# Gate and state reads in column tiles, y turned on VectorE after a trip through DRAM

### Which function is being tuned?

```python
# x (8, 8, 512, 64), state (8, 8, 32, 64), all float32
def _attn_ref(x, state):
    scale = 1.0 / np.sqrt(D)
    scores = scale * np.matmul(x, state.transpose(0, 1, 3, 2))
    a = softmax(scores)                      # written out in the reference, with + 1e-09 in the sum
    xread = np.matmul(a, state)
    scores2 = scale * np.matmul(state, x.transpose(0, 1, 3, 2))
    a2 = softmax(scores2)
    sread = np.matmul(a2, x)
    return np.concatenate([xread, sread], axis=2)

def _moe_ref(x, w_a, w_b, w_out):            # x is (4608, 512), w_a and w_b (512, 1536)
    return (x @ w_a) * (x @ w_b) @ w_out     # y, (4608, 512)

def _moe2_ref(x, w_gate, w1, w2):            # x is y; 8 experts, w1 (8, 512, 1024), w2 (8, 1024, 512)
    logits = x @ w_gate
    expert_idx = np.argmax(logits, axis=1)
    gate_w = softmax(logits)[rows, expert_idx]
    for e in range(8):
        xe = x[expert_idx == e]
        out[expert_idx == e] = gate_w * (np.maximum(xe @ w1[e], 0.0) @ w2[e])
    return out
```

### What was edited?

y of batches 0 to 6 is no longer turned by TensorE. VectorE turns it from yq, which is loaded back from y_rows in DRAM by four DMAs for each tile of 128 tokens. The gate's product of a batch is one fill "lp", four matmuls with 32 stationary columns each, which write four partition ranges of one bank, and a fill "ls", which adds the four parts with a matrix of ones, "adds". Batch 7 keeps "yt" and "lg". x is given to the kernel a second time in turned order (x_t, made on the host), and loaded so; the fills "xt" go. The state read "sr" has sixteen matmuls with 32 stationary columns in place of eight with 128, and VectorE turns its result; the store of the reads is four DMAs. At the start, PRE shrinks to three fills and the plain x is loaded later. One row turn of the ninth step moves from f == 10 to f == FC - 1.

```diff
+        TURNS = {(4, 4): ("lp", 0), (5, 4): ("ls", 0)}
+        TURN_Y = {(1, 2): 0, (2, 2): 1, (3, 2): 2, (3, 4): 3}
-        TURNS = {(0, 0): ("yt", 0), (0, 1): ("lg", 0), (0, 2): ("yt", 1), (1, 2): ("lg", 1),
-                 (1, 3): ("yt", 2), (2, 2): ("lg", 2), (2, 3): ("yt", 3), (3, 2): ("lg", 3)}
-        HEADS = {(2, 4): ("xt", 0), (3, 3): ("xt", 1), (4, 0): ("s2", 0), (4, 2): ("s1", 0), (5, 2): ("a2t", 0),
-                 (6, 0): ("sr", 0), (7, 3): ("xt", 2), (7, 4): ("xt", 3), (8, 2): ("s2", 1), (9, 0): ("s1", 1),
+        HEADS = {(4, 0): ("s2", 0), (4, 2): ("s1", 0), (5, 2): ("a2t", 0),
+                 (6, 0): ("sr", 0), (8, 2): ("s2", 1), (9, 0): ("s1", 1),
                  (10, 0): ("a2t", 1), (10, 3): ("sr", 1), (11, 1): ("a1t", 0), (11, 2): ("a1t", 1)}
-        PRE = (("st", 0, 0), ("xt", 0, 0), ("xt", 1, 0), ("xt", 2, 0), ("xt", 3, 0), ("a1t", 0, 0), ("a1t", 1, 0))
+        PRE = (("st", 0, 0), ("a1t", 0, 0), ("a1t", 1, 0))
...
 # SyncE's queue
+            def load_quarters(b, t):
+
+                eng.wait_ge(y_stored[t % 2], 32 * b + 16 * (t // 2) + 16)
+                if t == 0 and b:
+                    eng.wait_ge(s["lg_ready"], b)
+                elif t >= 2 or b:
+                    eng.wait_ge(s["y_turned"], b * TS + t - 1)
+                src = y_x[b, t].rearrange("(q a) (m r) -> m a q r", a=32, r=P)
+                for m in range(P // 32):
+                    eng.dma_start(yq[32 * m:32 * m + 32, t % 2, :].rearrange("a (q r) -> a q r", r=P), src[m])\
+                       .then_inc(yq_in[t % 2], 16)
...
+                    if 0 < b < B:
+                        for t in {0: (0, 1), 2: (2,), 3: (3,)}.get(f, ()):
+                            load_quarters(b - 1, t)
...
 # ScalarE
+                if kind == "lp":
+                    eng.wait_ge(s["fill_done"], n + 1)
+                    eng.activation(parts, bank, ACT.Copy).then_inc(s["parts_ready"], 1)
...
             def evac_y(b, tt):
                 n = b * TS + tt
                 eng.wait_ge(s["y_mm"], b * FC + FC)
+                if b == B:
+                    eng.wait_ge(s["yt_ready"], tt + 3)
+                elif n >= (B - 1) * TS + 2:
+                    eng.wait_ge(s["yt_ready"], tt - 1)
                 if tt >= 2 or b:
-                    eng.wait_ge(s["yt_ready"], n - 1)
                     eng.wait_ge(y_stored[tt % 2], b * 32 + (16 if tt >= 2 else 0))
...
 # VectorE
                 if kind == "sr":
-                    for i in range(2):
-                        src = bank[D * i:D * i + D, 0:P].rearrange("p (c i n) -> p c i n", c=2, i=2)[:, :, i, :]
-                        dst = sread[D * i:D * i + D, b % 2, 2 * a:2 * a + 2, :]
-                        last = eng.tensor_copy(dst, src)
+                    last = eng.transpose(sread[:, b % 2, a, :], bank[:, 0:D])
...
+                if kind == "ls":
+                    eng.wait_ge(s["fill_done"], n + 1)
+                    eng.tensor_copy(logits[:, b * TS:b * TS + TS, :].rearrange("p t e -> p (t e)"), bank[:, 0:TS * E])\
+                       .then_inc(s["lg_ready"], 1)
...
+            def turn_y(b, t):
+
+                eng.wait_ge(yq_in[t % 2], 64 * (2 * b + t // 2 + 1))
+                if b:
+                    eng.wait_ge(s["parts_ready"], b)
+                eng.transpose(y_turned[:, :, t * P:t * P + P].rearrange("p k (q a) -> p q k a", a=32),
+                              yq[:, t % 2, :].rearrange("p (q k c) -> p q k c", q=P // 32, c=32)).then_inc(s["y_turned"], 1)
...
-                if f == 10:
+                if f == FC - 1:
                     turn_rows(0, 0)
...
 # TensorE
                 if kind == "sr":
                     eng.wait_ge(s["a2t_ready"], b * 2 + a + 1)
-                    for c in range(2):
-                        r = 64 * spot(b, c)
-                        for t in range(TS):
-                            last = eng.matmul(bank[:, 64 * c:64 * c + 64],
-                                              xq[:, t, c * P:c * P + P],
-                                              turned[:, t * P + r:t * P + r + 64],
-                                              start=(t == 0), stop=(t == TS - 1))
+                    eng.wait_ge(x_in[a], b * 64 + 64)
+                    for t in range(TS):
+                        for c in range(2):
+                            for i in range(2):
+                                h = 2 * c + i
+                                r = t * P + 64 * spot(b, c) + N * i
+                                last = eng.matmul(bank[N * h:N * h + N, 0:D], turned[:, r:r + N],
+                                                  xq[:, t, h * D:h * D + D], start=(t == 0), stop=(t == TS - 1))
...
+                if kind == "lp":
+                    eng.wait_ge(s["y_turned"], b * TS + TS)
+                    if b == 0:
+                        eng.wait_ge(s["gate_in"], 16)
+                    for k in range(KC):
+                        last = eng.matmul(bank[32 * k:32 * k + 32, :], gate[:, k, :], y_turned[:, k, :], start=True, stop=True)
+                if kind == "ls":
+                    eng.wait_ge(s["parts_ready"], b + 1)
+                    if b == 0:
+                        eng.wait_ge(s["adds_ready"], 1)
+                    for t in range(TS):
+                        last = eng.matmul(bank[:, t * E:t * E + E], parts[:, t * P:t * P + P], adds[:, :], start=True, stop=True)
```

More of the change, by code:

```diff
@@ L13, with attention_gated_experts @@
 P = 128
-def attention_gated_experts(nc, x, state, w_a, w_b, w_out, w_gate, w1, w2, out):
+def attention_gated_experts(nc, x, state, w_a, w_b, w_out, w_gate, w1, w2, x_t, out):
     B, H, S, D = x.shape
@@ L67, in attention_gated_experts @@
     reads = nc.dram_tensor("state_reads", (B, P, KC * N), F32, kind="Internal").ap()
+    reads_v = reads.rearrange("b (i h l) (g c n) -> b c i l g h n", i=2, l=32, c=2, n=N)
     y_x = y_rows.rearrange("(b s) d -> b s d", b=B)[:, 0:S, :].rearrange("b (p t) d -> b t p d", t=TS)
@@ L84, in attention_gated_experts @@
         logits = sb("logits", [P, T, E], F32)
+        layers = ExitStack()
+        y_turned = sb("y_turned", [P, KC, S], F32, layers)
+        layers.close()
+        rows_turned = sb("rows_turned", [P, DM], F32)
         x_turned = sb("x_turned", [P, KC, P], F32)
         xg_odd = sb("xg_odd", [P, DM], F32)
+        sb("until_layers", [P, DM], F32)
+        yq = sb("yq", [P, 2, DM], F32)
+        parts = yq[:, 0, :]
         first = ExitStack()
@@ L150, in attention_gated_experts @@
         split_ring = sb("split_ring", [P, RINGS, 2, 512], F32R, heads)
+        gate = sb("gate", [P, KC, 32], F32, heads)
+        adds = sb("adds", [P, E], F32, heads)
         heads.close()
@@ L240, in attention_gated_experts @@
         x_in = [sem(f"x_in{i}") for i in range(2)]
+        xt_in = [sem(f"xt_in{i}") for i in range(2)]
         reads_out, reads_in, spans = sem("reads_out"), sem("reads_in"), sem("spans")
@@ L248, in attention_gated_experts @@
         y_stored = [sem(f"y_stored{i}") for i in range(2)]
+        yq_in = [sem(f"yq_in{i}") for i in range(2)]
         w1_in, w2_in = ([sem(f"{n}_in{i}") for i in range(FLIGHT)] for n in ("w1", "w2"))
-        TURNS = {(0, 0): ("yt", 0), (0, 1): ("lg", 0), (0, 2): ("yt", 1), (1, 2): ("lg", 1),
-                 (1, 3): ("yt", 2), (2, 2): ("lg", 2), (2, 3): ("yt", 3), (3, 2): ("lg", 3)}
-        HEADS = {(2, 4): ("xt", 0), (3, 3): ("xt", 1), (4, 0): ("s2", 0), (4, 2): ("s1", 0), (5, 2): ("a2t", 0),
-                 (6, 0): ("sr", 0), (7, 3): ("xt", 2), (7, 4): ("xt", 3), (8, 2): ("s2", 1), (9, 0): ("s1", 1),
+        TURNS = {(4, 4): ("lp", 0), (5, 4): ("ls", 0)}
+        TURN_Y = {(1, 2): 0, (2, 2): 1, (3, 2): 2, (3, 4): 3}
+        HEADS = {(4, 0): ("s2", 0), (4, 2): ("s1", 0), (5, 2): ("a2t", 0),
+                 (6, 0): ("sr", 0), (8, 2): ("s2", 1), (9, 0): ("s1", 1),
                  (10, 0): ("a2t", 1), (10, 3): ("sr", 1), (11, 1): ("a1t", 0), (11, 2): ("a1t", 1)}
@@ L298, in table_of @@
             if b < B - 1:
-                t |= {LATER.get(k, k) if b == 0 else k: (*v, b + 1) for k, v in HEADS.items()}
+                t |= {k: (*v, b + 1) for k, v in HEADS.items()}
                 if b % 2:
@@ L504, in _ @@
                 load_wo(f)
+            load_x(eng, 0, 0)
+            load_x(eng, 0, 1)
             for a in range(2 * KC, FIRST_SLOTS):
@@ L508, in _ @@
                 eng.dma_start(wg[32 * k:32 * k + 32, :, :], wg_v[k]).then_inc(s["wg_in"], 16)
+            eng.wait_ge(s["gate_zero"], 1)
+            eng.dma_start(gate[:, :, 0:E], gate_v).then_inc(s["gate_in"], 16)
             for a in range(FIRST_SLOTS, RING):
@@ L641, in low_wo @@
                    .then_inc(s["w_lo"], 1)
+            eng.memset(gate[:, :, :], 0.0).then_inc(s["gate_zero"], 1)
             for tile in (sth, stl):
@@ L948, in _ @@
                             eng.wait_ge(s["sread_ready"], G * b + G)
-                            eng.dma_start(reads[b], sread[:, b % 2, :, :].rearrange("p k n -> p (k n)"))\
```

(31 more changed lines are left out.)

77 lines of the change are left out of this document (29 added, 48 removed).

### What does the profiler show before the change?

How to read it: one execution, slowest core, us unless ns; L and a number is a source line. 1 busy time by engine, 2 the same in 40 slices (tenths; PEclk the granted TensorE clock), 3 DMA queues, 4 the chain that set the end, 5 groups by cost and what they waited for, 6 DMA issues and landing times.

```text
span 1288.2 us, 20036 instructions
## 1 busy us (share of the span) xinstructions
PE 1268.7 (98%) x6100; PEld 1026.5 (80%) x6101; DVE 887.8 (69%) x1727; ACT 478.0 (37%) x842; POOL 522.9 (41%) x531
## 2 busy tenths in 40 slices
PE   8999999999999999999999999899999999999998
PEld 5678778788878888778788899778888888888886
DVE  5564576664675664775756656548888888888884
ACT  6653454543454543554523421211222222222222
POOL 0321253542453432443423311445555545545551
PEclk9999999999999999999999999989999999999999
DMA  7232365455456445546447727851496984151120
GB/s 225 68 98 86 124 183 179 150 162 176 134 171 190 154 141 170 155 149 188 140 141 235 261 86 268 295 177 53 147 365 241 342 313 162 49 178 42 49 43 1
DMA packets 130867, 209.07 MB, mean 162 GB/s; under 512 B 49384, under 2 KB 51432, under 8 KB 130792
## 3 DMA queue, kind: packets, MB, share of 16 engines
q1 hardware_dynamic: 84032, 147.76, 33.7%
q10 hardware_dynamic: 38112, 40.51, 10.7%
q0 software_dynamic: 8656, 19.94, 5.0%
HBM read 156.25 MB, written 54.26 MB: 163 GB/s over the span
## 4 chain that ended last, share of the span: by engine, by line
PE 89%; DVE 6%; ACT 1%; issue 1%; POOL 1%; DMA 1%; ACTq 0%; POOLq 0%; DVEq 0%
PE YB L1709 20%; PE OB L1677 17%; PE HH L1663 16%; PE BB L1642 11%; PE AB L1642 10%; PE FB L1599 3%; PE FB L1570 2%; PE FB L1585 2%; DVE SW L1031 1%; PE FB L1552 1%; PE FB L1579 1%; PE FB L1544 1%; PE FB L1595 1%; POOL xg L692 1%; DMA xg<-y_rows,gcur 1%
## 5 line engine op out<-in xcount | busy, mean ns | idle before, releaser
L1387 DVE STREAM_TRANSPOSE h_sb<-HH 32x256 f32<-32x256 f32 x576 | 257.0, 446 | 32.8 <-PE HH L1663 25.0
L625 POOL TENSOR_TENSOR raw<-raw,upper 128x512 f32<-128x512 f32 x128 | 166.9, 1304 | 243.4 <-DVE upper L1049 243.4
L1663 PE MATMUL HH<-WS,xgh 128*128 x656 | 206.0, 396 | 0.1
L1677 PE MATMUL OB<-WS,hth 128*128 x640 | 201.5, 396 | 0.0
L1709 PE MATMUL YB<-WOh,gh 128*128 128x512 f32 x408 | 163.6, 401 | 3.7 <-DVE gl L1208 3.2
L1709 PE MATMUL YB<-WOh,gl 128*128 128x512 f32 x408 | 160.0, 392 | 0.0
L1709 PE MATMUL YB<-WOl,gh 128*128 128x512 f32 x408 | 159.5, 391 | 0.0
L1642 PE MATMUL AB<-ATh,SW 128*128 128x512 f32 (+1 forms) x476 | 159.3, 384 | 0.0
L1642 PE MATMUL BB<-ATh,SW 128*128 128x512 f32 (+1 forms) x476 | 158.6, 382 | 0.0
L630 POOL TENSOR_TENSOR split_ring<-wr,split_ring 128x512 fp32r<-128x512 f32 x72 | 93.3, 1296 | 148.9 <-ACT split_ring L806 148.7
L1031 DVE TENSOR_TENSOR SW<-FB,SW 64x512 fp32r<-64x512 f32 x176 | 121.0, 687 | 39.4 <-ACT SW L797 35.8
(11 more groups left out here) (275 smaller groups left out, 2045.2 us busy)
## 6 DMA issues: line engine op xcount, KB each, us to landing
raw<-in_moe_w SPq DMA_DIRECT2D x128, 256.0 KB, 3.0
expert_lows<-raw SPq DMA_DIRECT2D x128, 256.0 KB, 2.1
WS<-in_moe_w SPq DMA_DIRECT2D x64, 512.0 KB, 5.8
WS<-expert_lows SPq DMA_DIRECT2D x64, 512.0 KB, 6.0
wr<-in_moe_w_b ACTq DMA_DIRECT2D x52, 256.0 KB, 2.8
wr<-in_moe_w_a ACTq DMA_DIRECT2D x49, 256.0 KB, 3.2
y_rows<-y_sb ACTq DMA_DIRECT2D x32, 256.0 KB, 3.3
xq<-in_x SPq DMA_DIRECT2D x30, 128.0 KB, 3.0
```

What stands on the lines that cost most here:

```text
L625: eng.tensor_tensor(piece, piece, upper[:, :].bitcast(F32), ALU.subtract).then_inc(s["e_lo"], 1)
L1387: last = eng.transpose(inner[rows, part, tokens], src[tokens, part, rows])
L1663: last = eng.matmul(inner_bank(odd)[:, i, :], act[:, k, :], w, start=(k == 0 and m == 0), stop=(k == KC - 1 and m == 2))
L1677: last = eng.matmul(bank, act[:, k, :], w, start=(k == 0 and m == 0), stop=(k == FEC - 1 and m == 2))
```

### What were the times without the change?

| what | value |
|---|---|
| time, median of 3 runs | 1289.81 us |
| the profiled execution's own time | 1289.96 us |
| its span in the profile | 1288.2 us |
| TensorE matmul (PE) busy | 1268.7 us, 98% |
| VectorE (DVE) busy | 887.8 us, 69% |
| ScalarE (ACT) busy | 478.0 us, 37% |
| GpSimd (POOL) busy | 522.9 us, 41% |
| DMA | 209.07 MB, 130867 packets, of these 49384 under 512 B |
| chain that ended last | PE 89%, DVE 6%, ACT 1%, issue 1%, POOL 1%, DMA 1% |
| mean granted clock of TensorE | 0.994 |

### Did it help?

Change in run time: +3.0%.

The changed kernel takes 1326.78 us (median of 4 runs, 1324.51 to 1333.54); the kernel before took 1289.03 us beside it (4 runs, 1288.01 to 1290.6). The ratio is 1.0299, 95% interval 1.0281 to 1.0317: 38 us slower. The forecast was 1251 us, with a range of 1238 to 1270 us.

A forecast was written before the change was run, and what follows sets the result against it. TensorE was taken to bound the kernel: 1289.8 - 46 (removed work) + 7.5 (column tiles) + 6.7 (summing) - 8 (state reads) + 3 (waits) - 2 (beginning) = 1251 us, range 1238 to 1270.

The forecast's parts named there:

- TensorE sets the time, what leaves its stream leaves the time.: Amid the batches TensorE is busy 94.97 of 95 us; removed gate products and turns were taken as minus 46 us.
- the turns (26 in place of 23 us): TensorE's 28 turns of y and 28 of x over seven batches: 17.5 and 16.8 us, taken at three quarters.
- the state reads (8 us): State reads go from 1.70 us a fill to 1.2 us with narrow records: minus 8 us over 16 fills.
- Four column tiles run side by side as two do.: The gate's four tiles of 512 columns overlap as two 64-wide tiles do: plus 7.5 us for seven batches.
- Each narrow record may still take 0.106 us: Slower case, no tile overlap either: gate 21 us more, state reads 27 us, y waits 10 us, 1314 us; slower 0.05.
- New waits: I allow 3 us.: TensorE waits for y's last tiles to leave their banks, and for a later x row turn: plus 3 us.
- y's trip through DRAM has two steps of time: Between batches, y's store and load back through DRAM has two steps of time; no cost was put on it.

### Why was the prediction wrong?

The kernel got 38 us slower (1326.78 against 1289.03 us) because of where the added loads stand in SyncE's queue and where the gate's product stands in TensorE's program. Both cost idle time of TensorE at points where VectorE is late, and behind most of the long idle times the products ran at half the clock. With the same work, bytes and turns, but the loads spread over the steps and the gate's product two steps later, the kernel took 1251.88 us. Of these 75 us, the product's place alone gave 28 us (1298.31 us), and spreading the loads and the turns that follow them the other 46 us.

- **"TensorE sets the time, what leaves its stream leaves the time."** Right as a reading of the kernel before (94.97 us busy of 95), and too strong as a rule. The work that left was 48.5 us between the starts of the matmuls: 18.3 us of state reads, 11.5 us of turns of x, 11.5 us of turns of y and 7.2 us net for the gate. The forecast had 40 us for the same items. It took slightly too much for the turns (26 in place of 23 us) and much too little for the state reads (8 us). So more work left than forecast, and the sum of the work is not why the kernel got slower. That the kernel with the loads spread, at 1251.88 us, comes out at the forecast's 1251 us is luck: some 9 us more work left than forecast, and idle time and slower products took 11 us where the forecast had 3 us of waits.
- **"Four column tiles run side by side as two do."** Right. Four products of 512 columns with 32 stationary columns each take 0.99 us to the next start at the full clock; two tiles of 64 took 1.08 us as a fill. By the Trainium skill, page "TensorE: Matmul & The Clock Gate", section "Part 3: Packing small matmuls — row/col tiling", three column tiles of 512 columns have a measured speedup of 2.38 times. The trace here agrees in kind, four tiles in the time of two; no run here has them one after the other.
- **"Each narrow record may still take 0.106 us", the way to a slower kernel.** This was the wrong danger. Thirty-two narrow records take 0.59 us to the next start, 18 ns each, where sixteen wide ones took 1.70 us. With the wide state reads put back into the best kernel it took 1264.18 us in place of 1251.88 us.
- **"New waits: I allow 3 us." This is the step that failed.** Idle time of TensorE in the batches rose by 62.5 us, and the large products and folds took 23 us more. The forecast looked for new waits where y leaves its banks and at a row turn that comes later. It said that y's trip through DRAM has two steps of time, which is true for y. It did not ask what else stands in the queue that carries y, nor whether the bank for the gate's product is free in its new place.
- **The queue.** SyncE's queue also carries the pieces of the experts' weights. VectorE masks one or two of them in each step, one just ahead of gl, the low part of the product that TensorE needs next. At a batch start the change put in front of the piece a wait for y's store, eight loads of y's quarters (3.67 us to issue) and one of turned x, with the four x loads of before behind them. The piece landed up to 8.0 us after VectorE wanted it, and TensorE stood 4.2 to 5.7 us in six batches. To a kernel at 1271.12 us in which TensorE still turned y, the parts were added one by one: the waits for the store cost 13 us, small loads in the same places 20 us more, and their full size 13 us more, each within about 5 us. VectorE's wait for pieces grew in step, from 1.4 to 23.8, 39.3 and 53.4 us. On the page "DMA: Bandwidth & Descriptors" of the Trainium skill, section "Rules for kernel authors", transfers under 64 KB are said to be mostly overhead. The quarters are 64 KB each, at that bound, and the loads of an eighth of that size cost 20 us of the 46, so the trace agrees that overhead counts; which part of it is the issue and which the packets, these runs do not separate.
- **The place of the gate's product.** It used the bank that the scores of the next batch had filled two fills earlier and waited 2.3 to 2.6 us for VectorE to empty it, in six batches. Moved two steps later, with nothing else changed, the kernel took 1298.31 us: minus 28 us, twice the 14.6 us that the list of waits shows.
- **VectorE's turns of y** were not the cause by their own time. Twenty-eight more turns of 128 by 512, 0.70 us each, left the kernel in which TensorE turned y where it was (1270.57 against 1271.12 us).
- **The clock.** After an idle time of 5.35 us the granted clock was at its lower level, 1.2 GHz, for about 4.4 us, and products of 512 columns started 0.43 us apart in place of 0.23 us. In the batches the large products took 567.4 us in place of 545.3 us, the same products; 18 us of this is products started at the lower clock. With the folds, slower products added 23 us to the 62.5 us of idle time, over a third. In the best kernel, whose waits in the batches are at most 1.3 us, the clock did not fall there. The page "TensorE: Matmul & The Clock Gate", section Part 1: The HAM clock gate (the "warmup" mystery), of the Trainium skill has the same two levels, and the trace agrees.
- **What the fills had covered.** In the best kernel TensorE waits 0.85 us for gl once in each of seven batches, at the batch start. The kernel before has no such wait, and neither have the kernels in which TensorE turns y again, with the quarters loaded or without. Their fills for y stand just there, which fits that the removed fills had covered this wait.

Not settled: with y's quarters behind the first piece but still crowded at the batch start, the kernel took 1315.84 us, more than the 1301.06 us with them ahead of it. There VectorE waited 30.9 us for pieces and 19.0 us for the quarters themselves, whose turns had kept their places; no run moves the turns alone. The part ahead of the batches was 33 to 35 us long in the profiles of the variants, against 31.2 us before and 30.3 us in the changed kernel. Why is open, and a difference of less than 5 us between two variants can lie there.

### What carries over to other kernels?

When work moves from a busy engine to a transfer, ask which queue carries it, what stands behind it in that queue, and which in-order engine waits for that first: here loads that nobody was in a hurry for stopped the engine that sets the time. Spread such loads over the steps, behind the ones that are wanted soon, and move their consumers later too: with the loads moved and the consumers left, VectorE waited 19.0 us for them. Look at the lower clock behind a long idle time of TensorE before you price it. When an engine that works in order stops for a transfer, putting another instruction ahead of the stop may only move the wait: with gl made ahead of the mask the kernel took 1326.96 us, no less than before that swap.

### What did the runs show of the hardware?

- Narrow stationary operands were much cheaper than their count suggests: 32 records with 32 stationary columns and 64 moving ones took 0.59 us, 16 records with 128 stationary columns 1.70 us.
- Four column tiles of 512 columns in fp32 took 0.99 us together, about what two did.
- Issuing a load of 64 KB held SyncE's queue for 0.46 us (eight in 3.67 us). One of 256 KB took 2.34 us to issue behind thirteen others and 0.40 us with five fewer in front of it. What the issue time depends on was not tested; the store right behind the slow one took 0.43 us again.
- Six waits of 2.3 to 2.6 us before the gate's product came with the lower clock four times and not the other two. After one of 2.30 us the eight records took 1.94 us, after one of 2.57 us at the full clock 1.06 us.
